# The order of wide and narrow matmuls in the down projection of a fused attention and two-layer feed-forward kernel

## The edit

The loop over the two pieces of a part becomes the outermost one, and the pieces are sorted by width, widest first. Before, a 512 and a 256 alternate (a 256 first where k is odd), and both use the same weights; after, six matmuls of 512 columns with six different weights come first, then six of 256 with the same six weights again. The number of matmuls, of weight loads and of waits stays.

```diff
                 cols = slice(k * P, (k + 1) * P)
-                for r in range(2):
-                    for m, (s, g) in enumerate(((1, g_hi), (0, g_hi), (0, g_lo))):
-                        for n, (at, piece) in enumerate(out_pieces(k)):
+                wide_first = sorted(enumerate(out_pieces(k)), key=lambda piece: piece[1][1].start - piece[1][1].stop)
+                for n, (at, piece) in wide_first:
+                    for r in range(2):
+                        for m, (s, g) in enumerate(((1, g_hi), (0, g_hi), (0, g_lo))):
                             opens = not (k % 2 == 1 and n == 0)
                             last = nc.tensor.matmul(out_ps[:, at:at + piece.stop - piece.start],
                                                     d_ring[:, q % RING, s, r, cols], g[:, q % 2, r, piece],
```

## The computation

```python
def _moe_ref(x, w_in, w_out):
    h = x @ w_in
    g = np.where(h > 0.0, h, np.exp(np.minimum(h, 0.0)) - 1.0)
    return (g @ w_out).astype(np.float32)

def _moe2_ref(x, w_in, w_out):
    h = x @ w_in
    g = h * np.clip(h + 3.0, 0.0, 6.0) / 6.0
    return (g @ w_out).astype(np.float32)
...
x = _moe_ref(x, w_in, w_out)      # x: attention's output
return _moe2_ref(x, w_in2, w_out2)
```

## Baseline

| what | value |
|---|---|
| median of 3 runs | 983.94 us (983.9 to 983.98) |
| profiled execution, its own time | 984.01 us |
| its span | 982.2 us, granted TensorE clock 1.0 |
| TensorE matmul busy | 974.3 us, 99% of the span, 6210 matmuls |
| TensorE weight load busy | 918.5 us, 94%, 6210 loads |
| VectorE, ScalarE, GpSimd busy | 54%, 42%, 9% |
| chain that ended last | PE 95%; of it L1106 (down) 40%, L1080 (up) 35% |

### Profiler output for the unedited kernel

One profiled execution on the slowest core, in us unless ns is written; L12 is line 12 of the kernel. 1 busy time (PEld: TensorE's weight loads), 2 busy tenths in 40 slices (PEclk: granted clock), 3 DMA queues, 4 the chain that ended last, 5 costly groups with the idle time before them and its releaser, 6 DMA issues.

```text
span 982.2 us, 15493 instructions
## 1 busy us (share of the span) xinstructions
PE 974.3 (99%) x6210; PEld 918.5 (94%) x6210; DVE 533.9 (54%) x705; ACT 407.8 (42%) x541; POOL 89.3 (9%) x68
## 2 busy tenths in 40 slices
PE   9999999999999999999999999999999999999998
PEld 8999999998999999999999999999999999999997
DVE  5666677647667643456344575756634245433332
ACT  4334445545545442334423264544533234333322
POOL 2222376530000000000000000000000000000000
PEclk9999999999999999999999999999999999999999
DMA  5222222372867573544545236575865563536411
GB/s 157 82 79 62 63 76 81 101 282 95 312 238 277 217 319 141 213 168 186 196 159 226 95 140 239 219 293 197 307 278 212 206 235 131 224 146 272 149 55 65
DMA packets 45605, 176.59 MB, mean 180 GB/s; under 512 B 23408, under 2 KB 23536, under 8 KB 33264
## 3 DMA queue, kind: packets, MB, share of 16 engines
q1 hardware_dynamic: 45408, 175.65, 47.9%
q10 hardware_dynamic: 144, 0.20, 0.1%
HBM read 124.98 MB, written 50.86 MB: 179 GB/s over the span
## 4 chain that ended last, share of the span: by engine, by line
PE 95%; DVE 2%; ACT 1%; issue 0%; DMA 0%; DVEq 0%; ACTq 0%
PE out_ps L1106 40%; PE up_ps L1080 35%; PE qn_ps L1041 6%; PE kv_ps L1012 6%; PE proj_ps L980 5%; PE qn_ps L1028 2%; PE kv_ps L1015 1%; PE qn_ps L1050 1%; DMA qk_raw<-qk 0%; ACT g_hi L568 0%; DVE g_lo L856 0%; DVE d_ring L841 0%; ACT xo_hi L525 0%; DVE t_up L865 0%; DVE t_up L848 0%
## 5 line engine op out<-in xcount | busy, mean ns | idle before, releaser
L1080 PE MATMUL up_ps<-xo_hi,w_ring 128*128 128x384 f32 x1344 | 375.1, 337 | 1.2 <-ACT taps L575 0.4
L1106 PE MATMUL out_ps<-g_hi,d_ring 128*128 128x512 f32 (+1 forms) x1536 | 333.3, 339 | 0.0
L1106 PEld LDWEIGHTS out_ps<-g_hi,d_ring 128*128 128x128 f32 x1536 | 251.9, 188 | 26.6
L1080 PEld LDWEIGHTS up_ps<-xo_hi,w_ring 128*128 128x128 f32 x1344 | 246.1, 188 | 7.5 <-issue 2.8
L1080 PE MATMUL up_ps<-xo_lo,w_ring 128*128 128x384 f32 x672 | 225.9, 336 | 0.0
L1106 PE MATMUL out_ps<-g_lo,d_ring 128*128 128x512 f32 (+1 forms) x768 | 197.7, 339 | 0.0
L575 ACT ACTIVATE taps<-up_ps 128x384 f32<-128x384 f32 x144 | 70.6, 490 | 200.2 <-PE up_ps L1080 199.5
L1106 PEld LDWEIGHTS out_ps<-g_lo,d_ring 128*128 128x128 f32 x768 | 131.6, 189 | 18.0
L1080 PEld LDWEIGHTS up_ps<-xo_lo,w_ring 128*128 128x128 f32 x672 | 126.3, 188 | 3.8
L856 DVE TENSOR_TENSOR g_lo<-t_up,g_hi 128x1536 fp32r<-128x1536 f32 x48 | 84.4, 1759 | 49.0 <-ACT g_hi L568 49.0
L883 DVE TENSOR_TENSOR h_up<-taps,up_ps 128x384 f32<-128x384 f32 x48 | 26.6, 554 | 119.8 <-PE up_ps L1080 119.8
(11 more groups left out here) (91 smaller groups left out, 913.9 us busy)
## 6 DMA issues: line engine op xcount, KB each, us to landing
w_ring<-up_split SPq DMA_DIRECT2D x32, 1792.0 KB, 7.5
d_ring<-down_split SPq DMA_DIRECT2D x32, 1024.0 KB, 7.8
up_split<-w_ring SPq DMA_DIRECT2D x16, 1792.0 KB, 6.7
down_split<-d_ring SPq DMA_DIRECT2D x16, 1024.0 KB, 9.0
qk_raw<-qk SPq DMA_DIRECT2D x32, 320.0 KB, 4.0
w_raw<-w_up SPq DMA_DIRECT2D x16, 512.0 KB, 8.7
d_raw<-w_down SPq DMA_DIRECT2D x16, 512.0 KB, 7.0
v_ones<-v SPq DMA_DIRECT2D x16, 320.0 KB, 3.6
```

What stands on the lines that cost most here:

```text
L1080: last = nc.tensor.matmul(up_ps[:, bank, 0:HALF], w_ring[:, q % RING, s, cols], o[:, b, k, :], start=(first and m == 0), stop=(m == 5), sk ...
L1106: last = nc.tensor.matmul(out_ps[:, at:at + piece.stop - piece.start], d_ring[:, q % RING, s, r, cols], g[:, q % 2, r, piece], start=(i == ...
```

## Measured

Faster: a run takes 0.84% less time than it did.

The kernel with the change takes 975.73 us, the median of 4 runs (975.68 to 975.76), against 983.96 us before: 8.2 us less, a ratio of 0.9916 with a 95% interval of 0.9899 to 0.9933. The time lies inside the range that was forecast, but further down than the likeliest case.

A forecast was written before the change was run, and what follows sets the result against it. The prediction took TensorE's pace from matmul to matmul to bound the kernel. With cost by columns its sum was near zero; it expected a gain of one microsecond, 983.0 us, with a range from 973.0 to 986.0.

The forecast's parts named there:

- the likeliest case: Down parts: cost goes by columns, a run of 512 keeps 237 ns, sum near zero; one microsecond gained; within 0.2%: chance 0.5.
- TensorE's pace from matmul to matmul: Where the change acts: TensorE, busy 99% of the span, bounds the kernel; only the pace between matmuls counts.
- at most 3 ns a pair: Down parts: alternating 512 and 256 costs at most some 3 ns a pair over a uniform run, 3.5 us in 1,152 pairs.
- second case: Down parts: a matmul costs its columns and a fixed few ns; 512 at about 228 ns, pair 342, 10 us less.
- The way to slower: Runs of 256 in down parts: late loads not caught up, 4.8 us lost, 988.7 us; chance of slower 0.15.
- a floor of some 110 ns: Matmuls with changing weights: 128 columns take no less than 256 (110 against 114 ns), a floor about as long as 256 take.

## Afterwards

### Why the prediction was right in its range and wrong in its likeliest case

**What bounds the kernel.** The prediction took TensorE's pace from matmul to matmul to be all that counts, with no wait and no work added or removed. That held: 6210 matmuls and 6210 weight loads in both traces, no idle time ahead of the down matmuls in either, and 7.5 of the 8.2 us between their starts (405.5 to 398.0 us). The other 0.7 us came from the up products behind the parts, which its sum had at nothing.

**The main cause.** 512 and 256 columns in alternation cost more than in runs. A down part is six matmuls of each width. In alternation a pair took 352.0 ns from start to start (405.5 us for 1,152 pairs), with 229 to 241 ns for the 512; in runs it takes 345.5 ns (398.0 us), 227 for most of the 512 and 113 to 120 for the 256. The 6.5 ns for each of 1,152 pairs are the 7.5 us. With the alternation kept, but without repeated weights or changes of bank, the down parts took 406.4 us and the kernel 982.99 us. With the runs kept, but weights repeated and banks alternated, it took 975.65 us, the time of the change (975.73). With two matmuls of 384 columns instead, order made no difference: 984.44 us in alternation and 984.38 us in runs. So it is the order of unequal widths, and not what else the change moves.

**The step that failed: at most 3 ns a pair.** The prediction bounded the price of alternation by comparing 351 ns for a pair with 348 ns for two matmuls of 384. Both figures were off, by one to three nanoseconds, where 1 ns a pair is 1.15 us. The 351 ns came from the last steps, where down parts run alone; in the steps before them a pair took 352.3. The 348 ns came from 2.09 us for twelve up matmuls behind a down part, which begin slowly; once steady one takes 173.3 ns and two take 346.7. The runs that the change makes reached 345.5, mainly as the first 256 behind a 512 takes only 113 ns. So in place of 3 ns and 3.5 us the runs showed 6.5 ns and 7.5 us. Nor did the bound agree with the prediction's own second case, 342 ns for a pair, which lies below the 348 that it took for the least.

**The likeliest case: cost goes by columns.** Wrong: a run of 512 did not keep its 237 ns. In steady runs a matmul takes 226.7, 173.3 and 120.0 ns for 512, 384 and 256 columns. Each 128 columns more cost 53.3 ns, which is 2.4 GHz (the granted clock was 1.0, its upper level), and 13.3 ns are left over at all three widths: 213.3, 160 and 106.7 ns plus the same. This was the other case that the prediction held open, a fixed few nanoseconds, with 228 ns for the 512 and 10 us less in all. Its 228 was right to 1 ns. Its 114 ns for a 256, from one run of projections in the attention phase (over all such runs the median was 117), was too low: 118.5 ns on average after the change, 4.5 ns x 1,152 = 5 us; the alternating 512 had been 235.2 ns, not 237. The time fell into the range because its lower end, 973.0, left room for this case; the forecast itself, a gain of one microsecond, was 7.3 us off.

The Trainium skill, "TensorE: Matmul & The Clock Gate", section "Wait — 56ns, not 53.3ns?", gives back-to-back matmuls as the columns at 2.4 GHz plus about 2.5 ns. The form agrees with these runs of one width, the size does not: here it is 13.3 ns, with a weight load for every matmul, and the measurement decides.

**The way to slower: a run of 256 held up by its loads.** The prediction put 4.8 us on a floor of some 110 ns, which it read from a matmul of 128 columns that took about as long as one of 256. A 256 in a run did take 118.5 ns on average in place of 117.0 in alternation, 1.5 ns x 1,152 = 1.7 us, so the sign was right and the size a third of that; the 512 gave back more, 235.2 to 227.1 ns, 8.1 x 1,152 = 9.3 us. The difference is the gain of the down parts, 7.5 us but for rounding. The floor isn't shown: a 256 in a run is steady at 120.0 ns, with the same 13.3 ns over its columns as the wider ones, and just ahead of the 128 that was read, from 122.31 to 122.37 us, stands one that took 60 ns (over all 31 such runs the three matmuls of 128 columns took 58, 111 and 114 ns, medians from start to start):

```profile
122.31 0.22 PE L980 MATMUL proj_ps<-w_bd_hi,qk_lo 128*128 128x128 f32 x1
122.37 0.28 PE L980 MATMUL proj_ps<-w_bd_lo,qk_hi 128*128 128x128 f32 x1
```

**What stays open.** What in TensorE the alternation upsets is not shown. In the last steps of both traces each weight load begins 2 to 5 ns after the matmul ahead of it starts, so the loads' starts don't tell the two apart. Nor is a change of width the only thing that does it: with equal widths of 384 the first six matmuls behind each switch between up and down products took 28 ns more than steady, in alternation and in runs alike. That slow start is why equal widths, steady at 173.3 ns, gained nothing in all. Why the 512 behind an up product of 384 don't have it (228 and then 227 ns) was not tried.

### What to carry to other kernels

Where TensorE never idles and matmuls of two widths alternate, try runs of one width: the same instructions in another order gave 0.8% here, runs of three gave all but 1.1 us of it, and starting with the narrow width all but 1.2 us. Cutting the same columns into equal halves gave nothing (984.44 us). Read the pace from start to start at each place of a sequence, not from a mean of a window: a price of 6 ns in 350 decides, and a window that starts behind a switch holds a slow start. A stretch at the end of a kernel is no measure for the steps: here a part took 2.10 us at the end and 2.07 us in the steps after the change.

### What the runs showed of the hardware

- In a run of one width the time from start to start was 226.7, 173.3 and 120 ns for 512, 384 and 256 columns, each the columns at 2.4 GHz plus 13.3 ns, with a new weight load for each matmul; the bank, and whether the weights were the same as the ones before, made no difference (2072.6 and 2072.5 ns for a part).
- 512 and 256 in alternation cost 235.2 and 117.0 ns on average, after the change 227.1 and 118.5: in alternation the wide one pays and the narrow one gives a little back.
- After a switch the pace can take some matmuls to settle: behind a run of 256 in the last steps, six of 512 took 234 236 228 232 231 227 ns, behind an up product of 384 columns 228 and then 227; behind a switch between up and down products of 384 columns it was 172 175 178 185 176 182 and then 173 ns.
